# Cluster attention, mixture of experts and FFN in one kernel: where low parts of the expert stage are made, and the order of the work at its two ends

## What was changed

The low parts of the first expert's first weights are made on VectorE, after the routing, in place of GpSimd. The low parts of tiles 0 and 1 are made on VectorE straight from PSUM, which saves ScalarE's second copy for those two tiles. The hidden rows of the last tile are turned in the middle of the layer two of the tile ahead of it, and ScalarE copies them before it stores that tile's result; layer two waits for each half of the hidden rows by itself. The FFN's output weights are split before the first rows are combined.

```diff
+        s_xh = sem("first_xT_high_copied")
...
             def rows_low(j):                                    # GpSimd
-                pool.wait_ge(s_xa, 2 * j + 2)
+                pool.wait_ge(s_xa, 2 * j - 2)
                 pool.tensor_tensor(xT_lo[:], xT_all[:], xT_hi[:].bitcast(F32), ALU.subtract).then_inc(s_xl, 1)
...
-            for c in range(4):
-                at = slice(c * F, (c + 1) * F)
-                pool.wait_ge(s_whi, c + 1)
-                pool.tensor_tensor(w1_lo[:, 0, at], raw[:, c, :], w1_hi[:, 0, at].bitcast(F32),
-                                   ALU.subtract).then_inc(s_w1, 1)
...
                 gather_rows(j)
-                if j < 2:
-                    rows_low(j)
...
-            def second_layer(j, e):
-                pe.wait_ge(s_htl, 2 * j + 2)
+            def second_layer(j, e, turn_next=False):
                 pe.wait_ge(s_y, j + 1)
                 pe.wait_ge(s_w2, 4 * e + 4)
                 for fc in range(FC):
+                    if turn_next and fc == FC // 2:
+                        turn_hidden(j + 1)
+                    if fc % 4 == 0:
+                        pe.wait_ge(s_htl, 2 * j + fc // 4 + 1)
...
-                second_layer(j, e)
+                second_layer(j, e, not more)
...
             experts(TILES - 2, False)
-            turn_hidden(TILES - 1)
             second_layer(TILES - 1, expert_of(TILES - 1))
...
-                act.copy(xT_hi[:], src).then_inc(s_xa, 1)
-                act.copy(xT_all[:], src).then_inc(s_xa, 1)
+                early = isinstance(j, int) and j < 2
+                act.copy(xT_hi[:], src).then_inc(s_xh if early else s_xa, 1)
+                if not early:
+                    act.copy(xT_all[:], src).then_inc(s_xa, 1)
...
-            def hidden_copy(j):
+            def hidden_copy(j, last=False):
                 for half in range(2):
+                    if last and half:
+                        act.wait_ge(s_l2, j + 1)
                     act.wait_ge(s_htp, 2 * j + half + 1)
...
-            experts(TILES - 2, False)
-            hidden_copy(TILES - 1)
+            with act.Fori(0, TILES - 2) as j:
+                experts(j)
+            hidden_copy(TILES - 2)
+            hidden_rows(TILES - 1)
+            hidden_copy(TILES - 1, True)
+            store_rows(TILES - 2)
             store_rows(TILES - 1)
...
+            for c in range(4):
+                at = slice(c * F, (c + 1) * F)
+                dve.wait_ge(s_whi, c + 1)
+                dve.tensor_tensor(w1_lo[:, 0, at], raw[:, c, :], w1_hi[:, 0, at].bitcast(F32),
+                                  ALU.subtract).then_inc(s_w1, 1)
+
+            def rows_low(j):                                    # VectorE
+                dve.wait_ge(s_xh, j + 1)
+                dve.tensor_tensor(xT_lo[:], xt_bank.rearrange("p (c r) -> p c r", c=KC), xT_hi[:].bitcast(F32),
+                                  ALU.subtract).then_inc(s_xl, 1)
+
             dve.wait_ge(s_texp, 3)
+            rows_low(0)
             expert_w2(0)
+            rows_low(1)
             expert_w1(1)
...
+            dve.wait_ge(s_l2, TILES + 1)
+            ffn_weights(3)
             combine(0)
             combined_low(0)
-            dve.wait_ge(s_l2, TILES + 1)
-            ffn_weights(3)
             dve.sem_inc(s_fmx, 2)
```

More of the change, by code:

```diff
@@ L1012, in store_rows, with experts @@
                 act.dma_start(moe_pd[bass.ds(j, 1)].rearrange("a p n -> p (a n)"), y_rows[:]).then_inc(s_yst, 16)
-            def experts(j, more):
+            def experts(j):
                 hidden_copy(j)
                 hidden_rows(j + 1)
-                if more:
-                    rows_copy(j + 2)
+                rows_copy(j + 2)
                 store_rows(j)
@@ L1023, in _ @@
             rows_copy(1)
-            experts(0, True)
-            with act.Fori(1, TILES - 2) as j:
-                experts(j, True)
-            experts(TILES - 2, False)
-            hidden_copy(TILES - 1)
+            with act.Fori(0, TILES - 2) as j:
[4 more added lines that the diff above has]
+            store_rows(TILES - 2)
             store_rows(TILES - 1)
```

## The computation

```python
def _moe_ref(x, w_gate, w_noise, noise, w1, w2):        # x: 1536 x 512, 8 experts, w1 512 x 1024, w2 1024 x 512
    logits = x @ w_gate
    noisy_logits = logits + np.log1p(np.exp(x @ w_noise)) * noise
    top2 = np.argpartition(-noisy_logits, 2, axis=1)[:, :2]
    ...                                                  # top2_w: softmax over the two
    for e in range(E):
        for k in range(2):
            mask = top2[:, k] == e
            h = np.maximum(x[mask] @ w1[e], 0.0)
            out[mask] += top2_w[mask, k, None] * (h @ w2[e])

def _moe2_ref(x, w1, w2, w3, w_out):                     # 512 x 768 three times, 768 x 512
    h = np.maximum(np.maximum(x @ w1, x @ w2), x @ w3)
    return h @ w_out

def reference(...):                                      # attention: 2 x 8 heads, 768 rows, head size 64
    x = _attn_ref(...)                                   # scores masked to equal clusters, softmax, @ v
    return _moe2_ref(_moe_ref(x), ...)
```

## The kernel as it stood

| | before |
|---|---|
| time, median of 3 | 1024.67 us |
| profiled execution, time / span | 1023.9 / 1022.1 us |
| TensorE matmul busy | 909.7 us (89%) |
| VectorE, ScalarE, GpSimd busy | 527.4, 427.3, 308.7 us |
| TensorE busy in 340 to 370 us | 5.57 of 30 us, granted clock 0.57 |
| TensorE busy in 385 to 400 us | 10.06 of 15 us, granted clock 0.73 |
| TensorE busy in 460 to 560 us | 99.56 of 100 us, granted clock 1.00 |
| TensorE busy in 775 to 800 us | 10.15 of 25 us, granted clock 0.64 |
| low parts of weights, VectorE (L1300) | 75 x 1364 ns |
| high parts of weights, VectorE (L1298) | 75 x 885 ns |
| low parts of hidden rows, GpSimd (L597) | 62 x 1445 ns |

### Profiler output for the unedited kernel

The page is one execution under the profiler, slowest core; times in us unless marked ns, Lnnn a source line. Parts: engine busy times, 40 slices in busy tenths (PEclk is TensorE's granted clock), DMA queues, the critical chain, the costliest instruction groups (busy, mean ns, idle before and its releaser), DMA issues.

```text
span 1022.1 us, 17516 instructions
## 1 busy us (share of the span) xinstructions
PE 909.7 (89%) x5585; PEld 801.9 (78%) x5586; DVE 527.4 (52%) x914; ACT 427.3 (42%) x927; POOL 308.7 (30%) x285
## 2 busy tenths in 40 slices
PE   5899989998999417999999999999995699999998
PEld 4788878887888415888888888888884699999997
DVE  4888888888888686163652443424001433323222
ACT  3676777676767502333333343433331011112111
POOL 2133223322332224444443434444332210111000
PEclk9999999999999757999999999999997699999999
DMA  5112112121210236154452533323203110110100
GB/s 127 32 45 65 46 31 61 40 53 46 51 26 17 103 130 226 42 183 145 144 177 86 177 133 123 134 92 130 75 31 110 55 42 21 62 62 23 38 21 21
DMA packets 87064, 82.48 MB, mean 81 GB/s; under 512 B 57024, under 2 KB 63296, under 8 KB 87040
## 3 DMA queue, kind: packets, MB, share of 16 engines
q1 hardware_dynamic: 78176, 59.62, 19.2%
q0 software_dynamic: 4400, 14.42, 4.7%
q10 hardware_dynamic: 4464, 8.13, 2.1%
HBM read 67.74 MB, written 14.42 MB: 80 GB/s over the span
## 4 chain that ended last, share of the span: by engine, by line
PE 79%; DVE 11%; issue 4%; ACT 2%; DMA 2%; POOL 1%; SPq 0%; DVEq 0%; ACTq 0%; POOLq 0%
PE ps L773 18%; PE ps L775 17%; PE ps L774 17%; PE ps L698 5%; PE ps L724 5%; PE ps L790 2%; PE ps L681 2%; PE ps L661 2%; PE ps L671 1%; PE ps L688 1%; PE ps L781 1%; PE ps L690 1%; PE ps L672 1%; DVE probsT_lo L1191 1%; PE ps L658 1%
## 5 line engine op out<-in xcount | busy, mean ns | idle before, releaser
L1298 DVE CAST w_hi<-raw 128x1024 fp32r<-128x1024 f32 (+1 forms) x75 | 66.3, 885 | 234.4 <-PE ps L775 234.4
L773 PE MATMUL ps<-gT_hi,w_hi 128*128 128x256 f32 x432 | 123.8, 286 | 7.5 <-DVEq L1360 5.8
L597 POOL TENSOR_TENSOR hT_lo<-hT_all,hT_hi 128x512 fp32r<-128x512 f32 x62 | 88.3, 1445 | 134.9 <-ACT hT_all L1004 134.9
L774 PE MATMUL ps<-gT_lo,w_hi 128*128 128x256 f32 x432 | 123.2, 285 | 0.0
L775 PE MATMUL ps<-gT_hi,w_lo 128*128 128x256 f32 x432 | 123.1, 285 | 0.0
L773 PE MATMUL ps<-w_hi,xT_hi 128*128 x248 | 101.4, 409 | 6.5 <-POOL xT_lo L591 6.5
L773 PE MATMUL ps<-w_hi,hT_hi 128*128 x248 | 100.7, 406 | 5.3 <-POOL hT_lo L597 4.1
L1300 DVE TENSOR_TENSOR w_lo<-raw,w_hi 128x1024 fp32r<-128x1024 f32 (+1 forms) x75 | 102.3, 1364 | 2.6
L1169 DVE TENSOR_REDUCE negmax<-ps 128x1 f32<-128x768 f32 x96 | 91.5, 953 | 20.6 <-PE ps L690 13.0
L1191 DVE TENSOR_TENSOR probsT_lo<-ps,probsT_hi 128x384 fp32r<-128x384 f32 x192 | 97.4, 548 | 8.7 <-ACT probsT_hi L955 7.6
L775 PE MATMUL ps<-w_hi,xT_lo 128*128 x248 | 98.4, 397 | 0.0
(11 more groups left out here) (165 smaller groups left out, 1943.6 us busy)
## 6 DMA issues: line engine op xcount, KB each, us to landing
raw<-in_moe_w SPq DMA_DIRECT2D x64, 512.0 KB, 3.8
expert_out<-y_rows ACTq DMA_DIRECT2D x31, 256.0 KB, 2.0
qk<-in_q SPq DMA_DIRECT2D x32, 192.0 KB, 3.0
raw<-in_ffn_w SPq DMA_DIRECT2D x12, 384.0 KB, 2.9
qk<-in_k SPq DMA_DIRECT2D x16, 192.0 KB, 3.2
vals<-in_v SPq DMA_DIRECT2D x16, 192.0 KB, 2.9
x<-x_pair SPq DMA_DIRECT2D x8, 384.0 KB, 3.1
out<-y_sb SPq DMA_DIRECT2D x6, 512.0 KB, 2.8
```

The source lines that it names most:

```text
L597: pool.tensor_tensor(hT_lo[:, part, :], hT_all[:, part, :], hT_hi[:, part, :].bitcast(F32), ALU.subtract).then_inc(s_htl, 1)
L773: pe.matmul(dst, a_hi, b_hi, start=first, stop=False)
L774: pe.matmul(dst, a_hi, b_lo, start=False, stop=False)
L1298: dve.tensor_copy(hi, raw[:, c, 0:width]).then_inc(s_whi, 1)
```

## Timing with the edit

The edit saved 2.2% of the run time.

The kernel after takes 1001.48 us, the median of 4 runs (1000.43 to 1002.3), beside 1024.77 us for the kernel before on the same chip: a ratio of 0.9781, with a 95% interval of 0.9763 to 0.9799. That is 23.3 us less. The forecast was 18.3 us less, and the time lies 1.0 us under the range.

A forecast was written before the change was run, and what follows sets the result against it. TensorE was taken as full between first and last expert tile, so only the edges counted: front 11.0, last layer two 2.0, its clock 1.0 and output weights 4.3 sum to 18.3 us less, giving 1006.4 us, between 1002.5 and 1012.

The forecast's parts named there:

- The main cause: Front edge: GpSimd's four first low parts hold VectorE's routing; freeing it brings token table and first gather about 7.8 us earlier.
- ScalarE's casts of the same weights: Front edge, an experiment's rival: these casts or landing reads slow VectorE; putting first weights back costs under 2 us; no chance given.
- The low parts of tiles 0 and 1: Front edge: made on VectorE without the second copy, they bring 2 us at tile 0 and another 2 us at tile 1.
- between those it is full (about 12.3 us a tile), so only the two edges can move the end: Loop from first to last expert tile: TensorE never waits there, so the change gains nothing in it.
- The term for the gather: Front edge: the first gather now meets the weight loads, so an estimated 0.8 us is taken off the gain.
- The clock: Last tile's layer two: perhaps 1.0 us gained, as its first matmuls take 0.43 us where warm ones take 0.23.
- The 2.0 us of wait forecast for the last layer two: Back edge: last layer two follows half a hidden copy and the row copy, starting about 773.9 us instead of 775.93.
- The output weights: Back edge: their split, moved under the store and gather, frees about 4.3 us before the FFN's first matmul.

## Review

### Why the prediction was right in its way and wrong in its size

The forecast was 1006.4 us, from 1002.5 to 1012, with faster at 0.95. The kernel takes 1001.48 us. The direction and the largest cause were right; four terms were off. In the two traces the loop gave 2.7 us more than forecast, the gather 1.3, the clock 1.25 at the front and 1.4 at the last layer two, and the output weights 1.65 less: 5.0 us in all, beside the 4.9 us by which the time was missed.

**The main cause was right.** GpSimd's four low parts of the first weights held VectorE's routing: four operations took 2.0 to 2.3 us in place of 0.26, and the token table came 7.84 us late. Moving them to VectorE alone, in the kernel before, brought the gather 7.86 us forward and took the time from 1021.77 to 1013.49 us. Putting them back in the kernel after held four VectorE operations at 2.2 to 2.3 us again and gave 1009.64 us. What they cost on VectorE, 4.62 us, lies under the gather. ScalarE's casts of the same weights are no rival: they run beside the routing of the kernel after, whose operations take 0.26 us. The Trainium skill, page "SBUF — State Buffer", section "Who interferes with whom", says that a VectorE instruction with two SBUF inputs and a GpSimd instruction that reads SBUF contend; the traces agree: beside GpSimd's low parts a VectorE operation of 12 columns took 2.31 us, and a copy out of PSUM 0.24.

**The low parts of tiles 0 and 1 were right** in the two traces: 1.92 and 1.85 us, for 2 us each. With these alone put back on GpSimd they cost 1.09 and 1.84 us, since GpSimd then took 1.25 us for tile 0's, begun while VectorE waited for a load, and 2.15 in the kernel before, where it met VectorE's splits. With only the first weights' part in the kernel before, they still stood on GpSimd, and tile 1's layer one came 10.36 us behind tile 0's, against 10.42 in the kernel after: fewer half-clock matmuls made up for the longer wait. So the 3.8 us of the two traces are their size beside the late routing; once it is early, 2.4 to 2.9 us of waits are left to gain.

**The step that failed first: "between those it is full (about 12.3 us a tile), so only the two edges can move the end".** In the loop, too, layer two now waits for each half of the hidden rows by itself, and the prediction gave this no price. Before, six tile steps in the loop were 12.7 us and not 12.29, because GpSimd's low parts took 4.01 us in place of 2.54 when VectorE split weights beside them, and TensorE waited 0.4 us for the second half. That is 2.70 us of the measured gain, more than the 1.0 us by which the time missed the range. With the whole wait back in the loop alone, six steps of 12.73 to 12.75 us and 2.7 us of waiting came back, and the time was 1004.39 us. The average of 12.3 hid them; the list of TensorE's waits over the loop of the kernel before shows the six.

**The term for the gather had the wrong sign.** The prediction took off 0.8 us because the gather would now meet weight loads. It met them before too: gather to turning took 5.10 us before, 4.58 after, and 3.65 in the kernel with the first weights back on GpSimd, where hardly anything lands beside it. The contention is real, about 0.9 us in the kernel after (210 GB/s landed beside it, 73 where it took 3.65 us), but it was already in the old time. The 0.52 us gained go with GpSimd's issue of the gather, which got 0.73 us shorter (timelines of GpSimd, the first line before, the second after):

```profile
377.27 1.95 POOL L584 DMA_INDIRECT x_in<-x,row_token  x1 [14.21 <-DVE row_token L1292]
...
369.29 1.22 POOL L585 DMA_INDIRECT x_in<-x,row_token  x1 [21.78 <-DVE row_token L1291]
```

The issue took 1.95 us beside VectorE's splits of the next weights and 1.22 beside the low parts alone.

**The clock was under-sized.** At the front no clock was counted; in the two traces 6 matmuls of tile 1's layer one were at half clock before and none after, 1.25 us. At the last layer two 1.0 us was allowed and the traces show 2.43 (7.8 us of matmul starts before, 5.4 after). But that size belongs to one execution, the fastest of its kernel: behind the same pause of 2.38 us the last layer two had no half-clock matmul there and 7 or 8 in three others, 1.6 us more, and as many in a fourth behind 2.55 us. Against those four the clock gives 0.8 us, about the 1.0 forecast. The 2.0 us of wait forecast for the last layer two was right, 2.08 measured: 1.24 us come from the wait by halves and 0.84 from the early turn. With only the last tile's turn put back, the time was 1002.13 us; with the clock behind it the early turn is worth 0.7 to 2.3 us. The Trainium skill, page "TensorE: Matmul & The Clock Gate", section "Part 1: The HAM clock gate", says that the number of cold matmuls at a kernel's start varies from run to run; here it varied in the middle of a kernel too, with 7 and 12 half-clock matmuls of tile 0 in two executions of equal front work.

**The output weights gave less.** 4.3 us was forecast for the FFN's first matmul. The split's leaving gave 4.15, but beside it two of GpSimd's gathers of the combined rows took 1.75 and 1.54 us in place of 0.95, so the stretch gained 2.65. With the split put back the traces differ by 2.71 us and the medians by 3.5.

Three things stay open. The interval of the time is about 1.8 us to either side, so the parts of a microsecond rest on single traces. The parts put back one by one add up to 20.0 us by the medians or 27.0 by the ratios to the kernel before, around the 23.3 measured, so how much they overlap is not shown. And what makes the clock fall in one execution and not in the next, behind equal waits, no run here shows.

### What to carry to other kernels

Work put on an idle GpSimd can hold a VectorE chain that has nothing to do with it: look for an operation whose time jumps about ninefold at the same shape, and ask what GpSimd does beside it. Give each half of a double operand its own wait, even where the producer is far ahead on the average, and price every line of a diff, also one that looks like a side effect. Where TensorE's clock falls behind a wait in some executions and not in others, one trace sizes the wait, but not the clock.

### What was not expected of the hardware

- A VectorE operation beside GpSimd waits for about the whole of GpSimd's operation, not in proportion to its own size: 0.16 us of work took 2.31 us beside GpSimd operations of 2.3 us each. Beside a GpSimd low part of 1.25 us, VectorE's cast of 0.69 us took 1.75. No run here tried smaller chunks.
- The same neighbourhood costs GpSimd as well: two low parts 4.01 instead of 2.54 us, a gather's issue 1.75 instead of 0.95 us. The second slow gather, from 768.37 us, had only VectorE's two-input subtraction beside it (767.87 to 769.10 us), and still took 1.54 us; it did so in all five kernels that split the output weights there, and took 0.95 in the one with the split put back. But the first tile's gather was issued in 1.22 us with such subtractions beside it all the time, against 1.12 with VectorE idle, so the price is not a matter of the kind of operation alone.
- Equal work behind equal waits differed by 1.6 us (last layer two, 20.35 against 21.95 us for the stretch) and 2.8 of 3.3 us (front, 51.15 against 54.47 us) between executions through the granted clock.
